# Moving the raw query copy to the end of ScalarE's turn, with a new order of the first clears and loads

## What was changed

ScalarE's copy of the odd raw queries of pair N moves from the middle of its turn to the end. Ahead of the first turn, GpSimd rather than VectorE clears the key buffer, keys are loaded before queries, and ScalarE copies eight scratch elements of each partition. GpSimd's next waits count one more.

```diff
+        spark = att("spark", [P, 8])
@@ sync
             sp.wait_ge(setup_dve, 1)
             load_rows(al, alpha, 0, al_ld)
+            sp.wait_ge(setup_pool, 1)
+            load_rows(kr, k, 0, k_ld)
             sp.wait_ge(setup_dve, 2)
             load_rows(qr, q, 0, q_ld)
-            sp.wait_ge(setup_dve, 3)
-            load_rows(kr, k, 0, k_ld)
@@ scalar, body
                 if has_p:
                     states(last)
-                if has_n:
-                    odd_queries(N)
                 if has_l:
                     spread_decay(L, par)
                     scores_on(L, par)
@@
                     last_scores(L)
                     even_queries(L)
                     keys_out(L)
-
-            act.wait_ge(setup_pool, 1)
+                if has_n:
+                    odd_queries(N)
+
+            act.wait_ge(setup_pool, 3)
+            nc.scalar.copy(spark[:], warm[:, 8:16])
             odd_queries(0)
@@ vector
-            for t in (al, qr, kr):
+            for t in (al, qr):
                 nc.vector.memset(t[:], 0.0).then_inc(setup_dve, 1)
@@ gpsimd
+            nc.gpsimd.memset(kr[:], 0.0).then_inc(setup_pool, 1)
             nc.gpsimd.memset(warm[:], 0.0).then_inc(setup_pool, 1)
             nc.gpsimd.memset(decay[:], 0.0).then_inc(setup_pool, 1)
-            pool.wait_ge(setup_pool, 1)
+            pool.wait_ge(setup_pool, 2)
```

## The computation

```python
# q, k, v, alpha: (4, 8, 768, 48)
for t in range(S):
    state = alpha[:, :, t, :, None] * state + np.einsum('bhd,bhe->bhde', k[:, :, t], v[:, :, t])
    y[:, :, t] = np.einsum('bhd,bhde->bhe', q[:, :, t], state)
x = y.transpose(0, 2, 1, 3).reshape(3072, 384)
logits = x @ phi                     # phi (384, 32)
d = softmax(logits, axis=0); slot_in = d.T @ x
slot_out[e] = relu(slot_in[e] @ w1[e]) @ w2[e]      # 8 experts, 4 slots, F = 1024
x = softmax(logits, axis=1) @ slot_out
out = elu(x @ w_in) @ w_out          # F = 2048
```

## The kernel as it stood

| what | before |
|---|---|
| median of the timed runs | 541.16 us |
| profiled execution: its own time, its span | 539.88 us, 537.9 us |
| busy in the span: TensorE, VectorE, ScalarE, GpSimd | 86%, 71%, 49%, 11% |
| attention stage, 134 to 162 us: TensorE, VectorE, ScalarE busy, of 28 us | 22.43, 21.24, 15.80 us |
| granted clock in single microseconds of the turn near 134 us | 0.50 from 133 to 138; 1.00 from 138 to 144; 0.92, then 0.50 from 145 to 149 |
| round 1 (L396, 48 matmuls) in the turn near 222 us, at a granted clock of 1.00 | 0.94 us |
| DMA, 246 to 300 us, behind the attention stage | 0.99 busy, 360 GB/s |
| start: queries end ScalarE's wait; its table load; first matmuls | 6.46 us; 1.28 us; 8.00 us |
| clears at the start: VectorE, each of three; GpSimd's of decay | 0.70 us; 0.54 us |

### Its profile

The page is one execution under the profiler, slowest core; times in us unless marked ns, Lnnn a source line. Parts: engine busy times, 40 slices in busy tenths (PEclk is TensorE's granted clock), DMA queues, the critical chain, the costliest instruction groups (busy, mean ns, idle before and its releaser), DMA issues.

```text
span 537.9 us, 20519 instructions
## 1 busy us (share of the span) xinstructions
PE 462.6 (86%) x8612; PEld 417.0 (78%) x8612; DVE 382.0 (71%) x637; ACT 263.4 (49%) x493; POOL 60.9 (11%) x98
## 2 busy tenths in 40 slices
PE   2688776788777879879799699999999999999996
PEld 2677666777776778767334399999999999999996
DVE  5777776787777786744633699787777877777872
ACT  1145555555555445755202566554544544544541
POOL 0321222333332332000000000000000000000000
PEclk9996877777777775779899989999999999999999
DMA  7544444555555554238999500010100100100101
GB/s 156 150 118 105 100 109 105 118 127 127 127 127 127 127 128 122 66 96 292 380 373 400 206 0 1 7 54 1 59 0 0 58 0 0 58 0 1 58 1 58
DMA packets 50002, 55.73 MB, mean 104 GB/s; under 512 B 28336, under 2 KB 41904, under 8 KB 49584
## 3 DMA queue, kind: packets, MB, share of 16 engines
q1 hardware_dynamic: 49968, 55.29, 35.4%
HBM read 50.56 MB, written 4.72 MB: 103 GB/s over the span
## 4 chain that ended last, share of the span: by engine, by line
PE 59%; issue 16%; DMA 11%; ACT 5%; DVE 4%; SPq 3%; POOL 1%; DVEq 0%; POOLq 0%; ACTq 0%
PE ps L661 13%; PE ps L662 13%; PE ps L663 12%; DMA qr<-in_q 8%; PE ps L371 7%; PE ps L644 4%; SPq L274 3%; DMA wo_sb<-in_moe_w_out 3%; PE ps L449 2%; PE ps L437 2%; PE ps L585 2%; DVE QK L922 2%; ACT sc_out L725 1%; ACT decay L769 1%; PE ps L569 1%
## 5 line engine op out<-in xcount | busy, mean ns | idle before, releaser
L661 PE MATMUL ps<-whi,ghi 128*128 128x384 f32 x384 | 129.7, 338 | 2.2 <-DVE glo L1227 2.2
L662 PE MATMUL ps<-wlo,ghi 128*128 128x384 f32 x384 | 129.6, 337 | 0.0
L663 PE MATMUL ps<-whi,glo 128*128 128x384 f32 x384 | 128.7, 335 | 0.0
L922 DVE TENSOR_TENSOR QK<-QK,T 128x768 f32<-128x768 f32 (+1 forms) x80 | 73.7, 922 | 39.4 <-ACT qf L749 17.7
L881 ACT ACTIVATE e_sb<-ps 128x512 f32<-128x512 f32 x96 | 57.5, 600 | 89.9 <-PE ps L644 89.9
L371 PE MATMUL ps<-QK 48*64 48x64 f32 (+2 forms) x3072 | 74.6, 261 | 18.7 <-DVE sc L933 13.3
L371 PEld LDWEIGHTS ps<-QK 48*64 48x64 f32 (+1 forms) x3072 | 67.3, 172 | 26.8 <-issue 24.9
L661 PEld LDWEIGHTS ps<-whi,ghi 128*128 128x128 f32 x384 | 72.5, 189 | 3.6 <-issue 3.4
L662 PEld LDWEIGHTS ps<-wlo,ghi 128*128 128x128 f32 x384 | 72.5, 189 | 3.6
L663 PEld LDWEIGHTS ps<-whi,glo 128*128 128x128 f32 x384 | 72.5, 189 | 0.0
L1215 DVE SCALAR_TENSOR_TENSOR g_sb<-ps,e_sb 128x512 f32<-128x512 f32 x96 | 66.4, 692 | 3.3
(11 more groups left out here) (116 smaller groups left out, 571.8 us busy)
## 6 DMA issues: line engine op xcount, KB each, us to landing
w1a<-in_moe_w SPq DMA_DIRECT2D x16, 512.0 KB, 5.0
al<-in_alpha SPq DMA_DIRECT2D x32, 144.0 KB, 2.8
qr<-in_q SPq DMA_DIRECT2D x32, 144.0 KB, 3.7
kr<-in_k SPq DMA_DIRECT2D x32, 144.0 KB, 3.1
v_sb<-in_v SPq DMA_DIRECT2D x64, 72.0 KB
w2a<-in_moe_w SPq DMA_DIRECT2D x4, 1152.0 KB, 13.4
w2b<-in_moe_w SPq DMA_DIRECT2D x3, 1536.0 KB, 15.3
out_y<-o_sb SPq DMA_DIRECT2D x6, 768.0 KB, 3.5
```

The source lines that it names most:

```text
L661: pe.matmul(ps[:, a, 0:DM], g_h, whi[:, f, :], start=(f == 0), stop=False)
L662: pe.matmul(ps[:, a, 0:DM], g_h, wlo[:, f, :], start=False, stop=False)
L663: mm = pe.matmul(ps[:, a, 0:DM], g_l, whi[:, f, :], start=False, stop=(f == FT - 1))
L922: return nc.vector.tensor_tensor(out_, a, b, ALU.mult)
```

## Measured

Run time went down by 5.8%.

The changed kernel took 510.55 us (median of 4 runs, 506.73 to 511.76) against 541.13 us (540.26 to 541.62): ratio 0.9424, 95% interval 0.9373 to 0.9475. The profiled execution took 511.76 us, with a span of 509.7 us against 537.9 us.

The account below looks back on a forecast made before the run. The prediction took a circle through ScalarE, waiting for raw queries, to bound the attention stage. From 541.13 us, 24 to 27 us for the turns and 3 us for the clock give 513 us, range 502 to 521; faster 0.94.

Parts of the forecast that it names:

- The main cause: Attention stage: ScalarE waits for raw queries needed a turn later, 5.56 us in one turn, 82.0 us in 14 turns.
- A gain of 1.7 to 1.9 us a turn: Attention stage: net saving per turn after VectorE's product and the moved copy give some back; 24 to 27 us over 14 turns.
- its witness: The turn already without a raw query copy: 12.2 us between its L710 copies, against 14.1 us for the ordinary turn.
- The key transposes, forecast to begin 2.1 us earlier: TensorE in each turn: transposes of the keys start near 142.1 instead of 144.23, once the output copies free their banks.
- The output copies: ScalarE's four copies of the last pair: start at about 140.3 instead of 142.45 and end near 141.95.
- The clock, counted as 3 us: TensorE's clock, at 0.50 for five to six us of each turn: less idleness may save 0 to 15 us, 3 counted.
- the limit to further gain: VectorE, busy three quarters of a turn, forbids much more gain.
- The gain of the stage passes through whole: After the attention stage: the weight loads start on its end, so its 24 to 27 us should reach the total.
- The new start is worth about nothing: Ahead of the first turn: queries land one load later, but first matmuls need both loads, at 8.00 us as before.
- The way to a slower kernel: Wait turns into one for TensorE's outputs; 0.54 us copy delays next turn, 14 times 0.5 us: 548 us, chance 0.03.

## Looking back

### Why the prediction was right, and where a size was off

**The main cause: ScalarE waited, in its fixed order, for queries needed only a turn later.** A turn is here the stretch from one first copy of ScalarE's order to the next; the copy of the raw queries stands in 14 of them. The prediction named the wait in front of it as what holds the attention stage, 5.56 us in one turn and 82.0 us in 14 turns, since ScalarE's four output copies and through them TensorE's transposes of the keys stand behind it. That was right. With the copy at the end of the turn but the wait left in its old place, the kernel took 537.58 us; with the same copy and that wait gone, the start left as it was, it took 508.43 us. One wait is worth 29.2 us of a kernel that took 540.5 us beside them.

**A gain of 1.7 to 1.9 us a turn: right, at a like clock.** Ten turns before, at a granted clock of 0.72 to 0.75 (the eleven from 45.90 to 204.43 us, without the one at 0.84), lasted 14.36 us on average. The four turns after at 0.74 to 0.77, other than the long second one, lasted 12.63, 12.54, 12.72 and 12.66 us: 12.64 on average, 1.72 us less. Over 14 turns that is 24 us. The prediction had taken 12.2 us, the length of a turn before that had no raw query copy, as its witness, and it was a fair one. The size depends on the clock: at a clock of 1.00 in both, turns with the wait (ten matmuls added to the kernel before) lasted 14.27 us and turns without it 11.1 us (six after the change) or 11.2 us (twelve, with five matmuls added to the kernel with the copy moved alone): 3.1 us less. So 24 us is what the move gives with the clock left low, and not a share that the clock has no part in.

**The key transposes, forecast to begin 2.1 us earlier: too much.** From the start of the last output matmuls to the transposes it took 5.24 us before and 3.62 us after in a turn at the lower clock, 1.6 us less. The output copies did start as forecast, 1.28 us after those matmuls instead of 3.46 us. But TensorE then idled 0.97 us for VectorE's masked pick ahead of round 2, which stands before the transposes in its order, and in a turn at full clock 1.47 us. In the kernel before it had idled 0.52 us at the same place. I had left that wait out; it, and no longer the output copies, sets when the transposes begin.

**The clock, counted as 3 us: right in kind, too small.** The prediction took it that a lower clock held for five to six microseconds of each turn. The turn it read, 14.14 us long, had a mean clock of 0.74; with the levels 0.50 and 1.00 that works out to some 7.4 us at the lower one. The 14 turns lost 31.3 us in all, and about 24 us of it is there at a like clock, which leaves about 7 us. Six turns after ran at a clock of 0.95 to 1.00 and lasted 10.77 to 11.33 us, 11.1 us on average, 1.5 us less than those at 0.74 to 0.77. That the clock makes this difference was shown: with the move and five added matmuls that fill TensorE's idle stretch, twelve turns in a row ran at 1.00 and lasted 10.8 to 11.4 us, and the kernel took 503.1 us. VectorE, which the prediction named as the limit to further gain, was busy 10.2 to 11.7 us in each turn from 46 to 187 us; that it holds the turns at full clock is likely, but no run tested it.

**But the clock is a second term, not a rival cause.** Ten added matmuls in the kernel before, with the wait left in place, raised the clock of its turns to between 0.79 and 1.00, and it took 545.8 us. The five turns at 1.00 between 49 and 150 us lasted 14.27 us on average, against the 14.36 us above. With the wait the step from this mean clock to full level is thus worth 0.1 us a turn, and without it 1.5 us. In single microseconds of a turn the granted clock reads 0.50 or 1.00, that is 1.2 or 2.4 GHz, but for those in which it changes (0.92 from 144 to 145 us before). The 48 matmuls of a round take 1.54 us at the one and 0.92 us at the other. The Trainium skill, page "TensorE: Matmul & The Clock Gate", Part 1, says that the array's clock is gated by how busy the engine has lately been, and that activity releases the throttle; the traces agree, since five matmuls put into TensorE's idle stretch raised the mean clock of the span from 0.929 to 0.986.

**The gain of the stage passes through whole: nearly.** The 14 turns saved 31.3 us and the span 28.2 us. The turn behind them, which ran at 0.50 instead of 0.78, gave back 1.2 us, and all that follows 1.8 us. What in that last part gave it back stays open. The clock term came out some 4 us above what was counted and this one 3 us below, so that the time landed within 3 us of the forecast 513 us is in part luck.

**The new start is worth about nothing: right.** The start alone, with the copy in its old place, took 539.45 us, ratio 0.9978 (0.9943 to 1.0012). In the whole change the queries landed later by one load, 8.04 us instead of 6.46 us, but the first matmuls need both loads and began at 8.11 us instead of 8.00 us. ScalarE's table load moved from 6.46 us to 0.73 us, into time when nothing waited for it. It lasted 1.28 us in both. The Trainium skill, page "ScalarE: Activation LUTs", section "What ACT_TABLE_LOAD costs", gives about 1,283 ns for it, and the traces agree.

**The way to a slower kernel, the wait turned into one for TensorE and the copy in the next turn's way, did not come about.** ScalarE does wait for VectorE's scan now, 27.7 us in 14 turns from 20 to 195 us, and for TensorE's outputs 9.1 us in 13 times, where it had waited 82.0 us for the queries. The copy at the end of the turn costs little: moving the copy and keeping the wait even gained 2.9 us.

### What to carry to other kernels

On an engine that works in a fixed order, a wait for data of a later turn holds back all work behind it, however little its own instruction costs: put it behind the work of the present turn that other engines wait for. Size such a move by the chain behind it, not by the wait: 82 us of waiting were worth 29 us, as the next constraint (here VectorE's picks and products) soon takes over. A low TensorE clock was worth repairing here once that wait no longer closed the turn, and worth nothing before.

### What the runs showed of the hardware that I had not expected

A turn at full clock was not shorter while the queries were waited for. Each turn of the kernel before can be cut in three: up to the issue of the query load, from there to the end of ScalarE's wait, and from there to the end of the turn.

```profile
136.47 0.90 SPq L274 DMA_DIRECT2D qr<-in_q  x2
```

In the ten turns at a clock of 0.72 to 0.75 these parts took 4.32, 4.46 and 5.58 us on average; with ten matmuls added, in the five turns at 1.00, they took 3.95, 4.77 and 5.55 us. The faster clock brought the issue forward by 0.4 us, the load then took 0.3 us longer, and the last part, ScalarE's copies, did not change. Why the load took longer stays open. The loads of the values were issued 1.40 us behind it, but with this same distance it took anything from 4.30 to 5.34 us in those five turns, and 4.35 us in one of the kernel before.

After the move the clock alternated nearly turn by turn (0.96, 0.76, 0.96, 0.76 from 117 to 165 us), though each turn does the same work. Five added matmuls in a turn ended the alternation.
